# Attention and an MLP in one kernel: four chunks of h ahead of the first output product, and the tables of w_out made by other engines

## What was changed

TensorE makes all four chunks of h of block 0 before output products 0 and 1. Chunk 0 is still copied to `h_first`, and chunk 1 is now copied to `h_second`, which lies in `y_sb`; the caps of both read the banks. `y_sb` also takes the reciprocals of the next block, so `load_r(1)` waits for the gate of chunk 1. GpSimd makes no high or low parts of w_out any more: all are made by ScalarE (high) and VectorE (low), those of twin 0 during step 16. The sums of w_out are made in steps 10 to 14 except those of twin 5. In the last block the first half of y is added once its own bank is done.

```diff
-BY_VECTOR = (0, 1, 2, 3, 6, 7)
-BY_POOL = (4, 5)
+SUMS_IN_STEP = {10: ((0, 0), (0, 1)), 11: ((0, 2), (0, 3)), 12: ((1, 0), (1, 1)), 13: ((1, 2), (1, 3)),
+                14: tuple((twin, part) for twin in (2, 3, 4) for part in range(4))}
...
+        h_second = y_sb.rearrange("p t d -> p (t d)")
...
             def load_r(b):
                 if b == 1:
-                    sp.wait_ge(x_scaled, KC)
+                    sp.wait_ge(g_mul, 2)
...
             load_x(1)
-            load_r(1)
             store_x(1, 15)
...
             sp.wait_ge(r_stored, 2 * R_PARTS)
+            load_r(1)
...
-                if isinstance(n, int) and n == PAIRS - 2:
-                    for twin in (0, 1, 2):
-                        weight_sums(twin)
+                for twin, part in SUMS_IN_STEP.get(n, ()):
+                    weight_sum(twin, part)
...
             step(16, 0)
-            weight_sums(3)
-            scale_x(1)
-            weight_sums(4)
-            for e in range(2):
-                pool.wait_ge(pv_done[e], PAIRS)
-            weights_high(4)
-            weights_low(4)
             for e in range(2):
                 pool.wait_ge(x_stored[e], 32 * PAIRS)
-            weight_sums(5)
-            weights_high(5)
+            for part in range(4):
+                weight_sum(5, part)
+            scale_x(1)
             x_low(1)
-            weights_low(5)
...
-                    elif c == 2:
-                        pe.wait_ge(h_copied, 2)
-                    elif c > 2:
-                        pe.wait_ge(g_mul, c - 1)
+                    elif c > 1:
+                        pe.wait_ge(h_copied, c)
...
+                            if isinstance(b, int) and b == NB - 1 and twin == TWINS - 1 and (bank, weight) == (0, 2):
+                                mm.then_inc(last_rows, 1)
...
             hidden(0, 0)
             turn_reciprocals(1, 1)
-            hidden(0, 1)
-            for c in range(2, CHUNKS):
+            for c in range(1, CHUNKS):
                 hidden(0, c)
-                project(0, c - 2)
+            for c in range(2):
+                project(0, c)
...
+                        if isinstance(n, int) and n == PAIRS:
+                            for e, count in ((0, 4), (1, 4), (2, 1)):
+                                act.wait_ge(exp_done[e], count * PAIRS)
+                            weights_high(0)
                         take_x(word, p, m)
...
+            def copy_second_h():
+                act.wait_ge(x_scaled, KC)
+                act.wait_ge(cap_done, 2)
+                nc.scalar.activation(h_second, hidden_banks(1), ACT.Copy).then_inc(h_copied, 1)
...
-            weights_high(0)
+            for twin in (1, 2, 3):
+                weights_high(twin)
             for e in range(2):
                 act.wait_ge(pv_done[e], PAIRS)
+            copy_first_h(0)
             act.wait_ge(sums_kept, PAIRS)
-            weights_high(1)
-            copy_h(0)
-            weights_high(2)
+            weights_high(4)
+            exp_of(0, 0)
+            copy_first_h(1)
+            tanh_log(0, 0)
             take_reciprocals(1, 1)
-            copy_h(1)
-            tanh_softplus(0, 0)
-            tanh_softplus(0, 1)
-            weights_high(3)
+            exp_of(0, 1)
+            copy_second_h()
+            tanh_log(0, 1)
+            weights_high(5)
             tanh_softplus(0, 2)
+            x_high_part(1)
+            tanh_softplus(0, 3)
             weights_high(6)
             weights_high(7)
-            x_high_part(1)
-            tanh_softplus(0, 3)
...
                         if isinstance(n, int) and n == PAIRS:
+                            lower_weights(0)
                             reciprocals(1)
+                            lower_sums(0)
                         take_x(word, p, m)
...
             def sum_y(b):
-                dve.wait_ge(projected, TWINS * (b + 1))
+                if isinstance(b, int) and b == NB - 1:
+                    dve.wait_ge(last_rows, 1)
+                else:
+                    dve.wait_ge(projected, TWINS * (b + 1))
                 dve.wait_ge(y_added, 4 * b + 4)
                 for t in range(2):
+                    if t == 1 and isinstance(b, int) and b == NB - 1:
+                        dve.wait_ge(projected, TWINS * NB)
...
-            weights_low(0)
             weights_low(1)
+            cap_first(0)
+            weights_low(2)
+            cap_first(1)
+            weights_low(3)
+            weights_low(4)
+            cap(0, 1)
             take_reciprocals(1, 1)
-            cap(0, 0)
-            weights_low(2)
-            cap(0, 1)
-            gate(0, 0)
-            for q in range(2):
-                sums_of_gates(0, 0, slice(q, q + 1), 4 * q)
-                split_g(0, 0, q, 4 * q + 4)
+            prepare(0, 0)
+            split(0, 0)
             cap(0, 2)
             prepare(0, 1)
             split(0, 1)
-            weights_low(3)
+            cap(0, 3)
             prepare(0, 2)
-            cap(0, 3)
             split(0, 2)
+            weights_low(5)
+            prepare(0, 3)
+            cap(1, 0)
             weights_low(6)
             weights_low(7)
-            prepare(0, 3)
-            cap(1, 0)
             split(0, 3)
             prepare(1, 0)
```

More of the change, by code:

```diff
@@ L103, in tables_until @@
 def tables_until(twin):
-    return sum(2 if t < SEVEN else 1 for t in BY_VECTOR[:BY_VECTOR.index(twin) + 1])
+    return min(2 * (twin + 1), SEVEN + twin + 1)
 def sums_until(b, c):
-    at = 3 * b + c
-    return 4 * at + (4 if not isinstance(at, int) or at > 0 else 0)
+    return 4 * (3 * b + c)
 def first_token(b):
@@ L238, in attention_mlp @@
         p_sums = sem("p_sums")
-        p_hi = sem("p_hi")
-        p_ready = sem("p_ready")
         w_hi = sem("w_hi")
@@ L249, in attention_mlp @@
         h_half = sem("h_half")
+        first_capped = sem("first_capped")
         h_done = sem("h_done")
@@ L262, in attention_mlp @@
         y_taken = sem("y_taken")
+        last_rows = sem("last_rows")
         y_stored = [sem(f"y_stored_{t}") for t in range(2)]
@@ L301, in attention_mlp @@
         y_sb = both("y_sb", [P, 2, DM])
-        x_rec = y_sb.rearrange("p t d -> p (t d)").rearrange("p (c t) -> p c t", c=KC)
+        h_second = y_sb.rearrange("p t d -> p (t d)")
+        x_rec = h_second.rearrange("p (c t) -> p c t", c=KC)
         one = ExitStack()
@@ L553, in _, with weight_sum @@
                 pool.wait_ge(start_loaded[side], 16)
-            def weight_sums(twin):
+            def weight_sum(twin, part):
                 a1, a2, b1, b2 = raw_twin(twin)
                 t1, t2, t4 = [t_raw[:, t_slot(twin), j, :] for j in range(3)]
[L559 to L565, removed]
+                if part == 0:
+                    pool.wait_ge(w_out_loaded, 16 * (2 * twin + 2))
+                    nc.gpsimd.tensor_tensor(t1, a2, a1, ALU.subtract).then_inc(p_sums, 1)
+                elif part == 1:
+                    pool.wait_ge(p_sums, 4 * twin + 1)
+                    nc.gpsimd.tensor_tensor(t2, b2, t1, ALU.subtract).then_inc(p_sums, 1)
+                elif part == 2:
+                    pool.wait_ge(p_sums, 4 * twin + 1)
+                    nc.gpsimd.tensor_tensor(a2, b2, a2, ALU.subtract).then_inc(p_sums, 1)
+                else:
+                    pool.wait_ge(p_sums, 4 * twin + 2)
+                    nc.gpsimd.tensor_tensor(t4, b1, t2, ALU.subtract).then_inc(p_sums, 1)
             def rotate(e, p, m):
@@ L887, in wait_weights @@
             def wait_weights(twin):
[L888 to L891, removed]
+                pe.wait_ge(w_ready, tables_until(twin))
             def multiply(o, q, gate, twin, weight, width, start, stop):
@@ L1010, in take_x @@
                 nc.scalar.activation(xt[:, 0, :], x_bank(word, m), ACT.Copy).then_inc(x_taken[0], 1)
-            def step(n, m):
-                m = last_or(n, m)
-                for word in words_of(ACT_STEP, n, ACT_FIRST, ACT_LAST):
-                    p = n + shift(word)
-                    if word == "TQ-" and isinstance(n, int) and n == EARLY + 2:
-                        take_reciprocals(0, turn_pair(word, m))
-                    if not real(p):
-                        continue
-                    if word[0] == "S":
-                        exps(word, p, m)
-                    elif word[0] == "V":
-                        take_x(word, p, m)
-                    elif word == "TQ-":
-                        take_tails(p, m)
-                    else:
-                        take_p(word, p, m)
-            move_first(0)
-            move_second(0)
-            move_first(1)
-            move_second(1)
-            for n in range(PAIRS + 1):
-                step(n, n % 2)
-            def tanh_softplus(b, c):
-                m, g = m_sb[:, c % 2, :], chunk_at(b, c)
-                act.wait_ge(cap_done, g + 1)
-                nc.scalar.activation(m, m, ACT.Exp).then_inc(exp_m, 1)
-                act.wait_ge(exp_m, g + 1)
```

(124 more changed lines are left out.)

## What the kernel has to compute

```python
def _attn_ref(q, k, v):                      # batch 4, heads 8, seq 576, head_dim 64, f32
    q_rot, k_rot = (rotate(q), rotate(k))    # rotary embedding
    scores = (1 / np.sqrt(D)) * np.matmul(q_rot, k_rot.transpose(0, 1, 3, 2))
    attn = np.exp(scores - np.max(scores, axis=-1, keepdims=True))
    attn = attn / (np.sum(attn, axis=-1, keepdims=True) + 1e-09)
    return np.matmul(attn, v)

def _moe_ref(x, w_in, w_out):                # 2304 tokens, d_model 512, d_ff 2048
    h = x @ w_in
    sp = np.where(h > 20.0, h, np.log1p(np.exp(np.minimum(h, 20.0))))
    return ((h * np.tanh(sp)) @ w_out).astype(np.float32)
```

## The kernel as it stood

| | before |
|---|---|
| median of three runs | 623.36 us |
| profiled execution's own time | 620.67 us |
| its span | 618.9 us |
| TensorE matmul busy | 605.0 us (98%) |
| VectorE busy | 494.5 us (80%) |
| ScalarE busy | 396.9 us (64%) |
| GpSimd busy | 263.2 us (43%) |

### Profiler output for the unedited kernel

One profiled execution on the slowest core, in us unless ns is written; L12 is line 12 of the kernel. 1 busy time (PEld: TensorE's weight loads), 2 busy tenths in 40 slices (PEclk: granted clock), 3 DMA queues, 4 the chain that ended last, 5 costly groups with the idle time before them and its releaser, 6 DMA issues.

```text
span 618.9 us, 15098 instructions
## 1 busy us (share of the span) xinstructions
PE 605.0 (98%) x5850; PEld 522.4 (84%) x5850; DVE 494.5 (80%) x929; ACT 396.9 (64%) x625; POOL 263.2 (43%) x270
## 2 busy tenths in 40 slices
PE   8899999999999996999999999999999999999997
PEld 5666666666666686999999999999999999999996
DVE  6778878788788778997969879688689688696875
ACT  5777878878778867555465665655647465646552
POOL 3778788687878999640400302103004022021000
PEclk9999999999999999799999999999999999999999
DMA  5777667777676740010102102101121021020000
GB/s 196 203 237 241 204 196 208 229 214 237 197 194 188 196 110 0 1 35 35 49 22 69 35 0 68 34 34 34 34 68 34 1 68 34 0 68 0 34 0 34
DMA packets 45121, 59.41 MB, mean 96 GB/s; under 512 B 5008, under 2 KB 32784, under 8 KB 45072
## 3 DMA queue, kind: packets, MB, share of 16 engines
q1 hardware_dynamic: 45072, 58.76, 32.2%
HBM read 42.60 MB, written 9.51 MB: 84 GB/s over the span
## 4 chain that ended last, share of the span: by engine, by line
PE 87%; DVE 7%; DMA 2%; POOL 1%; ACT 1%; issue 1%; SPq 0%; DVEq 0%; POOLq 0%
PE ps_s L798 13%; PE ps_s L726 12%; PE ps_h L880 9%; PE ps_h L881 9%; PE ps_y L897 9%; PE ps_h L882 9%; PE ps_y L896 9%; PE ps_y L898 9%; PE ps_t L766 6%; DVE gh L1253 1%; DVE gl L1257 1%; DVE wout_lo L1303 1%; POOL wout_raw L576 1%; DMA start_t<-start_in 1%; DVE m_sb L1219 1%
## 5 line engine op out<-in xcount | busy, mean ns | idle before, releaser
L880 PE MATMUL ps_h<-xb_h,win_hi 128*128 128x256 f32 x576 | 160.4, 278 | 0.1
L881 PE MATMUL ps_h<-xb_l,win_hi 128*128 128x256 f32 x576 | 160.0, 278 | 0.0
L882 PE MATMUL ps_h<-xb_h,win_lo 128*128 128x256 f32 x576 | 159.9, 278 | 0.0
L1144 DVE TENSOR_SCALAR_CACHE_REDUCE minus_s<-ps_s 128x576 f32<-128x576 f32 x144 | 106.0, 753 | 27.4 <-PE ps_s L726 25.0
L1040 ACT ACTIVATE m_sb<-m_sb 128x1024 f32<-128x1024 f32 x36 | 38.2, 1060 | 138.3 <-DVE m_sb L1215 138.3
L628 POOL TENSOR_TENSOR x_raw<-x_raw,y_sb 128x256 f32<-128x256 f32 x36 | 34.6, 992 | 214.7 <-DMA y_sb<-r_early 122.0
L880 PEld LDWEIGHTS ps_h<-xb_h,win_hi 128*128 128x128 f32 x576 | 108.7, 189 | 1.1 <-issue 0.4
L881 PEld LDWEIGHTS ps_h<-xb_l,win_hi 128*128 128x128 f32 x576 | 108.5, 188 | 0.4
L882 PEld LDWEIGHTS ps_h<-xb_h,win_lo 128*128 128x128 f32 x576 | 108.3, 188 | 0.0
L726 PE MATMUL ps_s<-qk_b,qk_a 64*128 64x288 f32 (+1 forms) x320 | 95.1, 427 | 3.1 <-DMA qk_b<-qk_a 2.3
L979 ACT ACTIVATE prob<-minus_s,neg_max 128x576 f32<-128x576 f32 x128 | 97.6, 767 | 0.2 <-DVE minus_s L1144 0.2
(11 more groups left out here) (96 smaller groups left out, 1343.1 us busy)
## 6 DMA issues: line engine op xcount, KB each, us to landing
raw_b<-qk_in SPq DMA_DIRECT2D x15, 576.0 KB, 4.9
start_t<-qk_in SPq DMA_DIRECT2D x14, 576.0 KB, 4.9
v_st<-v_in SPq DMA_DIRECT2D x32, 160.0 KB, 3.7
x_transposed<-xt SPq DMA_DIRECT2D x64, 72.0 KB, 4.0
x_raw<-x_transposed SPq DMA_DIRECT2D x9, 512.0 KB, 3.8
y_out<-y_sb SPq DMA_DIRECT2D x18, 256.0 KB, 2.1
qk_b<-qk_a SPq DMA_DIRECT2D x30, 144.0 KB, 2.6
win_raw<-w_in SPq DMA_DIRECT2D x16, 256.0 KB, 4.9
```

Of the source, the lines that this page charges most:

```text
L880: nc.tensor.matmul(o, wh, xb_h[:, k, :], start=(k == 0), stop=False)
L881: nc.tensor.matmul(o, wh, xb_l[:, k, :], start=False, stop=False)
L882: mm = nc.tensor.matmul(o, wl, xb_h[:, k, :], start=False, stop=(k == KC - 1))
L1144: nc.vector.tensor_scalar(minus_s[:, ring(word)], ps_s[:, score_buf(word, m, p), :, 0:SIDE], -1.0, None, ALU.mult, ALU.min, accum_out=neg_ ...
```

## Forecast, written ahead of the run

The prediction took TensorE to bound the kernel: minus 8.6 for the hole, plus 4.0 for x of block 1, minus 0.7 at the end, plus 0.3 for sums, so minus 5.0, from 623.36 to 618.4 us, range 615.4 to 621.4.

## Timing with the edit

The edit saved 1.1% of the run time.

The changed kernel takes 615.81 us (median of four runs, 614.16 to 618.47) against 623.17 us (621.97 to 623.38): a ratio of 0.9894, 95% interval 0.9865 to 0.9924. That ratio stands for 6.6 us; the two medians are 7.4 us apart. The prediction was 618.4 us, range 615.4 to 621.4. The profiled execution took 618.47 us, its span is 616.4 us.

What follows compares the result with a forecast made beforehand.

Steps and rivals of the forecast that it cites:

- TensorE bounds the kernel, so what is won in block 0 reaches the end: From the first output product on, TensorE has nearly no idle time outside one stretch, block 0; gains there reach the end.
- The hole is worth 8.6 us: Block 0, before the first output products: TensorE waits 1.88 and 3.69 us, then about 3 us lost at half clock.
- The change puts chunk 3 of h into the hole: Block 0: 48 matmuls, 5.6 us, fill TensorE's wait, so that the first product starts near 245.5.
- GpSimd's tables had stretched VectorE's additions: First gates of block 0: tables on GpSimd stretched 128x128 additions from 0.37 to 0.72 us; now they are gone.
- The reciprocals' wait costs 4 us: x of block 1: reciprocals wait for chunk 1's gate, x ready at 256 to 258; TensorE loses 2.5 to 5 us.
- Each pair of gates is split ahead of its product: Block 0: VectorE splits both pairs of chunk 0 by 243, those of chunk 1 by 249.5 and 251.3, before their products.
- 0.69 us at the end: End of the kernel: the second half of y is added 0.69 us earlier, counted as minus 0.7.
- The sums in steps 10 to 13 cost 0.3 us: Attention steps 10 to 13: moved sums add 1.5 us to GpSimd's 10.4 busy of 13; 0.3 us taken for it.

Runs made afterwards that it cites:

- the second profile: The changed kernel run again with no edit, beside the kernel before: 616.48 us against 622.15 us, ratio 0.9894.

## Review

### Why the number was right, and what in the reasoning was not

The main cause of the gain: GpSimd's work no longer runs beside VectorE's while VectorE makes the first gates of block 0, so TensorE's hole ahead of the first output products closes. From the start of the first gate to the last low part of chunk 0 VectorE took 12.0 us before the change and takes 6.79 us after it. The first gate itself starts 1.2 us later (14.85 us after the first matmul of h, not 13.63 us), so that the gates of chunk 0 are complete 4.0 us sooner.

The same 128x256 addition takes 0.42 us beside an idle GpSimd and 0.85 us beside one that makes the low parts of tables. Where a pair of gates was split in the old way beside an idle GpSimd, it took 3.19 us; by that, both pairs undisturbed would have taken about 7.7 us from the start of the gate. This is an estimate, and it gives GpSimd's work 4.4 us of the 5.2 us and leaves 0.9 us to the making of both pairs in operations of twice the width.

With GpSimd's tables and sums put back and the new order of TensorE kept, the kernel took 622.12 us beside 622.15 us before: no gain. There the same instructions took 11.56 us instead of 6.79 us, and the first gate started 2.55 us later, as ScalarE waited for a sum from GpSimd. With the old order of TensorE and all else changed, the kernel took 616.79 us beside 616.48 us: the full gain.

**"TensorE bounds the kernel, so what is won in block 0 reaches the end": right.** From the first matmul of h to the last matmul the kernel before took 391.95 us and the changed one 386.42 and 386.36 us in two profiles; behind block 0 the traces show no wait of TensorE in any of them, so 5.5 us carried through 350 us unchanged.

**"The hole is worth 8.6 us": right in size.** With the reciprocals of block 1 also loaded early, the stretch fell to 383.85 us, 8.1 us under the kernel before, with 0.8 us of waiting for gates left in it.

**"The change puts chunk 3 of h into the hole": this step failed as a reason.** I counted the new order as what fills the hole, and VectorE's freedom as the condition for it. The runs turn this round. The new order with GpSimd's old work moved the hole to the other side of chunk 3, with waits of 1.54 us for the gates of chunk 0 and 3.46 us for those of chunk 1 and half clock after the second (11 matmuls in 2 us), and the 393.20 us from the first matmul of h to the last matmul are 1.25 us more than before. The old order with all the rest of the change gave all 5.5 us. With GpSimd out of the way both orders meet the same next gate, the low parts of x of block 1: TensorE's last wait for them ends 37.4 us after the first matmul of h in either order. The chunk only chooses whether TensorE waits 2.83 us before the first product, or 2.0 to 2.1 us in pieces later, with single groups of matmuls between them. So the number came out right with a reason that was only half right, and to that extent by luck. Work moved in front of a wait is a gain only if no second wait stands behind it. Where the reciprocals were loaded early, no such wait stood there; by the two waits (2.83 and 0.78 us) the order may be worth about 2 us in that kernel, an estimate that no run tested.

**"GpSimd's tables had stretched VectorE's additions": right, and it was the main thing.** Nine additions on GpSimd that nothing waits for brought back a part of it: VectorE's additions went from 0.42 to 0.72 us until the very end of GpSimd's work, and the time from the first matmul of h to the last matmul grew by 1.75 us. But the short time that I took for the undisturbed one, 0.37 us for a 128x128 addition at 238.58 us, was not beside an idle GpSimd. It lay beside GpSimd's high parts of the tables; the long one, 0.72 us at 243.01 us, lay beside its low parts, which have two inputs:

```profile
238.25 1.89 POOL L654 TENSOR_SCALAR wout_hi<-wout_raw 128x256 fp32r<-128x256 f32 x4 [0.19 <-POOL t_raw L565]
...
242.06 3.00 POOL L659 TENSOR_TENSOR wout_lo<-wout_raw,wout_hi 128x256 fp32r<-128x256 f32 x4
```

Beside an idle GpSimd this addition takes 0.29 us. So GpSimd's high parts cost VectorE little, and its low parts and sums cost it most. The Trainium skill, in SBUF — State Buffer, "Who interferes with whom", says that a VectorE instruction with two inputs in SBUF contends with a GpSimd instruction that reads SBUF, and that one with at most one SBUF input outside the two-port modes does not. The traces agree: the cap of 128x1024, read from PSUM, takes 1.21 to 1.23 us with GpSimd busy or idle, and a gate with h in PSUM takes 1.22, while a gate with its h copied to SBUF took 1.23 us beside an idle GpSimd and 1.21 to 1.82 us beside a busy one. By that rule a copy of h into SBUF also exposes the gate that reads it.

**"The reciprocals' wait costs 4 us": the mechanism right, the term too large.** The chain runs as I wrote it: the gate of chunk 1 ends at 250.4, the scaling starts at 255.34 us and the low parts at 260.08. Putting the copy of h elsewhere and loading the reciprocals early saved 2.5 us of the stretch and 3.0 us of the median (613.48 us). The term was 1.5 us too high. I had allowed for half clock after this wait; the granted clock stayed at 1.00 through waits of at most 0.78 us, 1.23 us in the second profile, with matmuls between them. And TensorE came to x later than I had reckoned, as the two products before it took 11.0 us (10.5 us in the second profile) and not 9.6. That x itself was ready when I had said is two errors that cancel: the gate came 1.3 us late, counted from the first matmul of h, and the reciprocals were in use 4.9 us after their issue where I had allowed 6.5.

**"Each pair of gates is split ahead of its product": nearly.** I had the first tanh end near 235.3 us as before, but before the change that is where it starts; it ended at 236.2 us, and in the changed kernel 1.2 us later still, counted from the first matmul of h. The gates of chunk 0 were done 1.3 us after the time I gave, still well ahead of their product. The last gates of chunk 1 came 0.63 us late in one of two profiles. With two products back to back, VectorE must wait until the first product's second pair has been read (it stood 0.52 us on a matmul of that product), which I had not looked at, and GpSimd's scaling of block 1 then stretched its last two operations to 1.23 and 1.08 us.

**"0.69 us at the end": right.** From the start of the last matmul to the end of the span 4.3 us became 3.6 us in every kernel with the changed sum of y. In the timeline of the changed kernel the last half of y stands alone behind the last matmul:

```profile
612.76 0.39 PE L873 MATMUL ps_y<-wout_hi,gl 128*128 128x512 f32 x1
613.18 0.69 DVE L1324 TENSOR_TENSOR y_sb<-y_sb,ps_y 128x512 f32<-128x512 f32 x1 [0.69 <-PE ps_y L873]
```

**"The sums in steps 10 to 13 cost 0.3 us": nothing of it is seen.** The steps of the attention took 183.17 us between the first and the 15th copy of x, before and after; among the other kernels with the sums moved, one took 183.73 us and the others 183.15 and 183.17 us. A wait for v in step 15, 1.2 us in one profile of the changed kernel, was 0.15 us in the other, and 0.42 and 0.52 us in two kernels that have the sums in their old places.

In sum, by the traces: 5.5 us in block 0 and 0.7 us at the end, 6.2 us, against my 5.0. The medians moved by 7.4 and 5.7 us in the two sessions. The rest is not explained by a run. The start differs by more than that: in code that no kernel here changed, the first copy of x comes up to 2.6 us later in one execution than in another, after a load of q and k that landed late, and that is the only thing seen in the traces that could account for it.

What stays open is the split of the 2.9 us between 389.35 us, which the kernel before reached with the tables of twins 4 and 5 moved alone, and 386.42 us. The sums out of the first gates' way, the first chunk's gates made undivided and the first table made in step 16 all lie in it. With the tables moved alone, VectorE took 10.37 us for the gates of chunk 0. By the undisturbed pair that is 2.7 us for the sums of GpSimd beside them and 0.9 us for the narrower operations, against 6.79 us; this is an estimate of VectorE's time alone. How much of it reaches the end wasn't isolated, nor the 1.36 us that TensorE waited there for the low sums of a later twin.

### What to carry to other kernels

Before work is put into a hole, follow the chain behind it to the next wait: if that one is set by the same slow engine, the hole only moves. Where VectorE has small additions and splits on the path, see what GpSimd does beside them, as twice the time for the same shape in two places of the timeline is the sign; the work can be moved to the time before, or to ScalarE, even if the engines' busy shares look unbalanced after it. And when a buffer gets a second use, ask which load then has to wait for that use to end.

### What the runs showed of the hardware that I had not expected

- An operation of VectorE with two SBUF inputs, and a cast from SBUF to SBUF, took up to two and a half times as long beside GpSimd, and how much depends on what GpSimd does. The 128x256 additions take 0.42 us alone, 0.50 us beside GpSimd's high parts of tables, 0.72 us beside its additions of one buffer with itself, and 0.85 us beside its low parts. The 128x128 additions take 0.29 us alone, 0.37 us beside the high parts and 0.72 us beside the low ones, which is as much as the wider ones took beside the plain additions.
- GpSimd pays as well: its 128x256 additions for the sums of w_out take 0.74 us alone and 1.45 to 1.77 us beside VectorE's low parts of tables.
- Waits of 1.88 and 2.83 us on TensorE with full work before them left the granted clock at 1.00; after waits of 3.16, 3.46 and 3.69 us it was 0.50 for the next 4 to 6 us. Near 24 us, where TensorE has less work in front, the length of the wait did not tell: after waits of 1.87 and 1.90 us the clock was 0.50 and 0.57 in the window of 24 to 26 us, after waits of 1.81 and 1.93 us in two other executions it was 1.00.
- The late load of the second pairs at 23 us can cost more than its lateness: in the first profile of the changed kernel TensorE waited 1.87 us instead of 1.16, the granted clock fell to 0.50 for the window of 24 to 26 us, and the kernel was 2.4 us behind for the rest of its time. In the second, with 1.93 us and no fall of the clock, it was 1.5 us behind.
